# Low halves of the first sixteen weight pieces: by TensorE and ScalarE instead of GpSimd, loads on the sync queue

### Which function is being tuned?

```python
def _attn_ref(r, k, v, w, u):              # B, H, S, D = 4, 8, 768, 48
    for t in range(S):
        cur = np.einsum('bhd,bhe->bhde', u[None] * kt, vt)
        y[:, :, t] = np.einsum('bhd,bhde->bhe', rt, state + cur)
        state = wt[:, :, :, None] * state + np.einsum('bhd,bhe->bhde', kt, vt)

def _moe_ref(x, w_in, w_out):              # 3072 tokens, 384 -> 2048 -> 384
    h = x @ w_in
    g = h * np.clip(h + 3.0, 0.0, 6.0) / 6.0
    return g @ w_out

def _moe2_ref(x, w_gate, w_val, w_out, rms_g):   # 384 -> 1536 -> 384
    xn = x / np.sqrt(np.mean(x * x, axis=-1, keepdims=True) + 1e-06) * rms_g
    g = xn @ w_gate
    return g * (1.0 / (1.0 + np.exp(-g))) * (xn @ w_val) @ w_out
```

### What was edited?

The low halves of pieces 0 to 15 no longer come from GpSimd. TensorE adds `ident x raw` (float32) and `minus x high half` (float32r, `minus` being the negative identity) in bank `ps_o[2]`, and ScalarE copies the bank into the low half. The steps take 2, 2, 2, 2, 2, 0, 3, 3 pieces; all high halves of a step are now made before `kd_mul`. Pieces 0 to 18 are loaded by the sync engine, behind the loads of groups 0 and 1; the first two are no longer split ahead of the first step.

```diff
+        minus = sa("minus", [P, P], F32R)
-        NFIRST = 2
-        span0 = [(NFIRST + 2 * max(i - 1, 0), NFIRST + 2 * i) for i in range(HU)]
+        early = [2] * (PAIRS + 1) + [0] + [3] * (HU - PAIRS - 2)
+        span0 = [(sum(early[:i]), sum(early[:i + 1])) for i in range(HU)]
+        NEARLY = 2 * HU
+        def turned(s):
+            return max(s - 1, 0) // PAIRS
# sync engine
-            for b in range(1, B):
-                load_group(0, b)
+            load_group(0, 1)
+            for n in range(NEARLY + SRING - SLAG):
+                if n == 2 * PAIRS + SRING - 2:
+                    load_group(0, 2)
+                lo_taken(sp, n - SRING)
+                load_piece(sp, n)
+            load_group(0, 3)
# ScalarE
-                if ahead < len(order):
+                if NEARLY + SRING - SLAG <= ahead < len(order):
+            def lo_copy(n):
+                act.wait_ge(p_wlo, n + 1)
+                act.activation(order[n][2][:, 1, :], ps_o[2][:, 0:DM], ACT.Copy).then_inc(s_wlo, 1)
-                        if f is None and todo:
+                        while f is None and todo:
                             split_hi(todo.pop(0))
                         kd_mul(unit(*nxt), nxt[1])
...
+                    if f is None:
+                        for n in range(*pieces[s]):
+                            lo_copy(n)
-            for n in range(SRING - SLAG):
-                load_piece(act, n)
-            for n in range(NFIRST):
-                split_hi(n)
# GpSimd
-            for n in range(NFIRST):
-                split_lo(n)
+            pool.wait_ge(const, NCONST - 1)
+            pool.tensor_scalar(minus[:, :], ident[:, :], -1.0, 0.0, ALU.mult, ALU.add).then_inc(const, 1)
-            run1(None, 0, before, span0)
+            run1(None, 0, before, none)
+            pool.wait_ge(s_wlo, NEARLY)
# TensorE
+            def piece_lo(n, groups):
+                need(pe, s_wlo, n)
+                need(pe, s_x1lo, groups)
+                pe.wait_ge(s_whi, n + 1)
+                pe.matmul(ps_o[2][:, 0:DM], ident[:, :], raw[:, n % SRING, :], start=True, stop=False)
+                pe.matmul(ps_o[2][:, 0:DM], minus[:, :], order[n][2][:, 0, :], start=False, stop=True).then_inc(p_wlo, 1)
# transpose_y, where the bank is ps_o[2]
+                    pe.wait_ge(s_wlo, span0[PAIRS * (b + 1) + 1][0] if b < HU // PAIRS - 1 else NEARLY)
# a step on TensorE
                         scores(ca, i)
...
+                    todo = list(range(*span0[s])) if f is None else []
+                    if todo:
+                        piece_lo(todo.pop(0), turned(s))
                     if o is not None:
                         outputs(ca, o)
+                    for n in todo:
+                        piece_lo(n, turned(s))
```

More of the change, by code:

```diff
@@ L141, in build @@
         s_id = sem("s_id")
-        NCONST = 8
+        NCONST = 9
         s_cum, s_inv, s_rd, s_rdb, s_ki = (sem(n) for n in ("s_cum", "s_inv", "s_rd", "s_rdb", "s_ki"))
@@ L147, in build @@
         p_sc, p_kt, p_st, p_y, p_yt = (sem(n) for n in ("p_sc", "p_kt", "p_st", "p_y", "p_yt"))
-        s_whi, s_wlo, s_wlo2 = sem("s_whi"), sem("s_wlo"), sem("s_wlo2")
+        s_whi, s_wlo, s_wlo2, p_wlo = sem("s_whi"), sem("s_wlo"), sem("s_wlo2"), sem("p_wlo")
         p_up, p_dn = sem("p_up"), sem("p_dn")
```

### What did one profiled run look like?

How to read it: one execution, slowest core, us unless ns; L and a number is a source line. 1 busy time by engine, 2 the same in 40 slices (tenths; PEclk the granted TensorE clock), 3 DMA queues, 4 the chain that set the end, 5 groups by cost and what they waited for, 6 DMA issues and landing times.

```text
span 1049.8 us, 14975 instructions
## 1 busy us (share of the span) xinstructions
PE 1016.2 (97%) x5100; PEld 851.1 (81%) x5100; DVE 607.0 (58%) x1121; ACT 409.7 (39%) x901; POOL 300.3 (29%) x323
## 2 busy tenths in 40 slices
PE   4889999999999999999999899999999999999998
PEld 4779998888888888888887688888888888888887
DVE  7777887666665766666458646336336345345332
ACT  4455555444443544544354522322322322312222
POOL 5574544443433434344343300100101001001000
PEclk9999999999999999999999999999999999999999
DMA  8542332212211311220042300100100000000000
GB/s 210 144 122 83 74 85 77 68 46 76 67 45 45 95 47 45 75 67 22 0 147 79 127 17 1 61 0 12 48 0 30 30 0 30 30 0 0 31 1 30
DMA packets 30674, 56.87 MB, mean 54 GB/s; under 512 B 2736, under 2 KB 21168, under 8 KB 30640
## 3 DMA queue, kind: packets, MB, share of 16 engines
q1 hardware_dynamic: 20848, 43.06, 14.5%
q10 hardware_dynamic: 9792, 13.37, 4.4%
HBM read 46.60 MB, written 9.83 MB: 54 GB/s over the span
## 4 chain that ended last, share of the span: by engine, by line
PE 81%; DVE 9%; issue 4%; ACT 3%; POOL 2%; DMA 1%; ACTq 0%; DVEq 0%; POOLq 0%; SPq 0%
PE bank L822 29%; PE bank L806 14%; PE bank L808 14%; PE bank L807 14%; PE bank L862 3%; PE bank L892 3%; DVE ki L538 2%; PE bank L883 2%; PE bank L888 1%; DVE act_g L590 1%; DVE cum L530 1%; PE bank L901 1%; DVE w_dn L597 1%; PE bank L869 1%; POOL gs L721 1%
## 5 line engine op out<-in xcount | busy, mean ns | idle before, releaser
L822 PE MATMUL bank<-gs,w_dn 128*128 128x512 f32 (+1 forms) x1656 | 383.6, 377 | 0.4 <-POOL gs L721 0.4
L822 PEld LDWEIGHTS bank<-gs,w_dn 128*128 128x128 f32 x1656 | 289.4, 189 | 52.4 <-POOL gs L721 1.2
L806 PE MATMUL bank<-xs,w_up 128*128 (+2 forms) x603 | 236.0, 391 | 3.4 <-DVE act_g L590 3.4
L808 PE MATMUL bank<-xs,w_up 128*128 (+2 forms) x603 | 226.5, 376 | 0.0
L807 PE MATMUL bank<-xs,w_up 128*128 (+2 forms) x603 | 225.8, 374 | 0.0
L721 POOL TENSOR_TENSOR gs<-act_g,gs 128x512 fp32r<-128x512 f32 (+1 forms) x112 | 128.8, 1150 | 264.0 <-ACT gs L415 263.8
L672 DVE TENSOR_TENSOR act_u<-act_u,bank 128x512 f32<-128x512 f32 x72 | 49.5, 688 | 153.9 <-ACT act_u L481 153.9
L806 PEld LDWEIGHTS bank<-xs,w_up 128*128 128x128 f32 x603 | 114.1, 189 | 28.6 <-DVE act_g L590 4.3
L808 PEld LDWEIGHTS bank<-xs,w_up 128*128 128x128 f32 x603 | 113.9, 189 | 21.1
L807 PEld LDWEIGHTS bank<-xs,w_up 128*128 128x128 f32 x603 | 114.3, 189 | 19.4 <-issue 1.4
L407 ACT ACTIVATE act_u<-bank,half 128x512 f32<-128x512 f32 (+1 forms) x112 | 69.8, 623 | 124.9 <-PE bank L808 118.9
(11 more groups left out here) (75 smaller groups left out, 1233.5 us busy)
## 6 DMA issues: line engine op xcount, KB each, us to landing
inT<-in_wrkT SPq DMA_DIRECT2D x48, 288.0 KB, 4.7
inN<-in_vrkN SPq DMA_DIRECT2D x24, 576.0 KB, 4.2
raw<-in_w_out ACTq DMA_DIRECT2D x28, 192.0 KB, 2.4
x_dram<-xo SPq DMA_DIRECT2D x6, 768.0 KB, 3.3
x<-x_dram SPq DMA_DIRECT2D x6, 768.0 KB, 4.4
out<-xo SPq DMA_DIRECT2D x5, 768.0 KB, 3.3
raw<-in_w_in ACTq DMA_DIRECT2D x16, 192.0 KB, 3.4
raw<-in_w_gate ACTq DMA_DIRECT2D x12, 192.0 KB, 2.5
```

The costliest lines, as they stand in the source:

```text
L806: pe.matmul(dst, w_hi, x_hi, start=first, stop=False)
L808: last = pe.matmul(dst, w_lo, x_hi, start=False, stop=end)
L822: last = pe.matmul(ps_o[m][:, tok], w[:, wp, m * P:(m + 1) * P], gs[:, f % GRING, xp, tok], start=f == 0 and a == 0, stop=f == nf - 1 and ...
```

### How long did it take before?

| what | before |
|---|---|
| median of 3 runs (lowest to highest) | 1052.88 us (1051.67 to 1052.96) |
| span of the profiled execution | 1049.8 us |
| execution's own time, of the runs above | 1051.67 to 1052.96 us |
| PE, DVE, ACT, POOL busy over the span | 97%, 58%, 39%, 29% |
| first scan on DVE starts | 8.64 us |
| first product with w_up starts | 44.26 us |
| window 8.6 to 46.6 us: PE, DVE, ACT, POOL busy | 29.03, 33.65, 17.96, 19.91 us |

### What did the forecast say?

VectorE was taken to set the first stage's pace, about 3.5 us a step; -4.5 - 3.2 - 1.0 + 1.5 + 2.2 + 1.5 + 2.5 = -1.0 us gave 1052 us, range 1046 to 1066.

### Faster or slower?

Change in run time: +2.2%.

| | before | after |
|---|---|---|
| median (lowest to highest) | 1052.91 us (1051.67 to 1052.96) | 1075.99 us (1073.21 to 1077.94) |
| span of the profiled execution | 1049.8 us | 1076.2 us |
| first scan on DVE starts | 8.64 us | 8.29 us |
| first product with w_up starts | 44.26 us | 69.33 us |
| DVE busy between those two | 31.38 us | 27.06 us |

The changed kernel is slower: the ratio is 1.0218, with a 95% interval of 1.0204 to 1.0233, which is 23.1 us. Nearly all of it arises in the first stage: the spans of the two profiled executions differ by 26.4 us, and the first product with w_up starts 25.07 us later. The four runs of the changed kernel are not alike: the one of 1073.2 us had a mean granted TensorE clock of 0.995, the other three, 1074.8 to 1077.9 us, of 0.987 to 0.989. The profile is that of the longest.

What follows compares the result with a forecast made beforehand.

Steps and rivals of the forecast that it cites:

- GpSimd off VectorE's back frees 4.5 us: Stage before the first w_up product: without the sixteen GpSimd subtractions, VectorE's scans and products lose 4.5 us of excess time.
- A piece costs TensorE 1.9 us slow or 0.8 fast: First stage: a piece's two added products take TensorE 1.9 us at 1.2 GHz or 0.8 at 2.4 GHz, by estimate.
- the 6.6 that the prediction added up for TensorE: First stage, clock not rising: a step costs TensorE 6.6 us, attention alone taking about 2.8 of a step.
- At the fast level two pieces give 3.0 to 3.3 us a step, three 4.1: First-stage steps at 2.4 GHz: TensorE takes 3.0 to 3.3 us with two pieces, about 4.1 with three; ScalarE the same.
- its gains for VectorE and the tail (-4.5 and -3.2): First stage: 4.5 us freed on VectorE; 3.2 us saved in the tail and first products by an earlier clock rise.
- its costs for the steps (+1.5 and +2.2): First stage: 1.5 us for two-piece steps above VectorE's pace, 2.2 us for the two three-piece steps.
- those for the first loads and the slow start: Start of the stage: first input -1.0 us, piece 0 behind both groups +1.5, slow-level steps before the rise +2.5.
- The clock rises early in the stage and stays: First stage: denser TensorE work should raise the clock early instead of at 49 us; slow steps before cost 2.5 us.
- The 3.2 us of gain in the tail: End of the first stage: with the clock raised earlier, the tail and the first products save 3.2 us.
- Piece 0 late costs 1.5 us, first input 1 us sooner: First loads: piece 0 behind both groups costs 1.5 us; first input, no longer beside three weight pieces, lands 1 us sooner.
- The strongest way to slower: First stage: clock never rises, sixteen pieces add 30 us to TensorE, some 10 in idle time; 1073 us, no own chance given.

### Why was the prediction wrong?

The main cause: sixteen low halves that GpSimd made beside the others were put on TensorE and ScalarE, which hand them back and forth in a fixed order and through a single bank, and this takes longer than the attention step that they were to hide in. With the low halves back on GpSimd and all else of the change kept, the kernel took 1055.0 us against 1076.0; so products and copies cost 21 us of 23.1, and the new loads and schedule 2.1.

The forecast was 1052 us, from a sum of 1.0 us less than before; measured were 23.1 us more.

Split by the runs, the 23.1 us are about:

- 3.3 us for piece 0, which the sync engine loads behind two groups. With three loads issued at the start the first piece was multiplied 3.3 us sooner.
- 10.4 us that stay with the clock at its 2.4 GHz level in the whole stage. With early loads, and TensorE's idle time filled with products that nobody reads so that the clock stays high, the kernel took 1063.3 us against 1052.9 before. The kernel before had its whole stage at 1.2 GHz.
- 9.4 us for the clock level, as the remainder. In its profile the changed kernel ran at 1.2 GHz for all but 20 us of the stage.

The shares aren't independent: the late load leaves TensorE idle, and with three loads issued at the start both heavy steps ran at 2.4 GHz in the profile, and three of that kernel's four runs agree with it in time and granted clock. That the idle time is the reason is likely, not shown.

Point by point:

- *GpSimd off VectorE's back frees 4.5 us.* Right in size, and nothing of it shows in the time. VectorE's busy time in the stage went from 31.38 to 27.06 us, and a scan from up to 1.26 to 0.43 us. But VectorE no longer set the pace: it waited for TensorE's outputs, 1.8 us in a step of two pieces at the high clock. The Trainium skill, SBUF — State Buffer, section "SBUF: two separate sides", says that VectorE and GpSimd share one pair of ports as an exclusive lock; the scan's durations agree, 0.41 us alone and 1.23 beside a GpSimd subtraction of 1.00 us that had started just ahead of it.
- *A piece costs TensorE 1.9 us slow or 0.8 fast.* Right: 1.74 us (22.71 to 24.45 us) and 0.90 us (34.42 to 35.32 us) from the first start to that of the next operation. Nearly all at the low level, a step of two pieces took 7.1 us, against the 6.6 that the prediction added up for TensorE.
- *At the fast level two pieces give 3.0 to 3.3 us a step, three 4.1.* This is the step that failed. It took the fuller of the two engines, as if each could work at its own pace. Measured with the clock high throughout: 4.6 us and 7.8 to 8.0. In a step of two pieces the loop runs through ScalarE's order: the last bank copy of a step stands ahead of the copies and the split that TensorE's next piece waits for. With the high halves made a step earlier, the same work at the same level took 3.96 and 3.97 us a step in two runs. In a step of three the bank comes in too: piece and copy follow each other, 1.63 us from one piece to the next (42.14 to 43.77 us with the clock held high), of which TensorE stands idle for 0.58. With the bank copy cut to 8 columns the kernel with the clock held high took 1060.9 instead of 1063.3 us. So the order and the copies are shown to be in the loop; neither run removes it, and how the 10.4 us divide between them is open. In the prediction's terms: with its gains for VectorE and the tail (-4.5 and -3.2) and its costs for the steps (+1.5 and +2.2), but without those for the first loads and the slow start, the sum is -4.0 us. The run that matches it, with the first loads early and the clock held high, measured +10.4. That is 14.4 us of the 24.1 between forecast and time. A smaller slip: the prediction had 3.5 us for all eight steps before; the first seven took that on average, but the last, with the outputs of two units, took 6.2, and its 8.0 us stand against those.
- *The clock rises early in the stage and stays.* It rose at about 28 us, which is 12 us into the dense work, and fell at about 48.6 us, after TensorE had stood for 2.8 us at the start of the first step of three pieces. Then the two steps with three pieces each, the heaviest, ran at 1.2 GHz: 10.1 and 12.2 us against 7.8 and 8.0 with the clock held high. The prediction had 2.5 us for steps at the low level before the rise, and nothing for a fall. The 3.2 us of gain in the tail never came; the first products with w_up began at 1.2 GHz as before. The Trainium skill, TensorE: Matmul & The Clock Gate, "Part 1: The HAM clock gate (the "warmup" mystery)", has the clock set by how busy the array has recently been; the fall to 0.50 right behind the stand agrees. The trace has more than that sentence explains: the clock then stayed at 0.50 to 72 us, though TensorE was busy for 19.99 of 23.40 us, and with the first three loads early a stand of 2.4 us at the same place left it high.
- *Piece 0 late costs 1.5 us, first input 1 us sooner.* Both were mis-sized. The wait was 3.3 us longer than with early loads, and the first scan came 0.35 us sooner.
- *The strongest way to slower*, a clock that does not rise in the stage, was priced at 1073 us. The time was 1076.0, so the price was near, but by luck: the clock did rise for 20 us, and 10.4 us of the loss stay with the clock high throughout.

Left open: what a second bank for the pieces would do, and what another order on ScalarE would, as no run has both the clock high and the loads in time for it. It is open too what sets the clock level from one execution to the next.

### What carries over to other kernels?

Work moved to engines with idle time must be checked against the order in which each engine serves it, not only against their totals: draw the loop from the last operation of a step to the first of the next, and add it up. Where nothing else stands between two pieces, one bank between a producer and a consumer makes their times add, not overlap. A contention that goes from one engine is worth only what that engine still sets.

Where a stage runs at TensorE's lower clock, added products cost about twice (1.74 against 0.90 us a piece here), and the level can be low in just the heaviest steps, as here behind a wait of 2.8 us. Read several executions before a clock level is put down to an edit.

### What did the hardware show that was not expected?

- In these profiles the first low stretch isn't seen in the granted clock. Before 28 us the windows of the changed kernel show 1.00, while the product of 256 columns takes 1.05 to 1.19 us against 0.59 later; its duration is the safer reading. After the fall at 48.6 us the windows do show 0.50.
- In the kernel before, TensorE was busy without a gap from 13.15 to 21.67 us, and its products kept the durations of 1.2 GHz. The rise came at about 49 us, after the products with w_up had run back to back from 44.26 us.
- The same program is near an edge: in the profiles, with the first three loads early, the two heaviest steps took 15.5 us at the high level against 22.4 at the low. The level also changes with no edit at all: one of four runs with early loads took 1075.8 us at a mean granted clock of 0.986, the others 1067.1 to 1069.1 at 0.993 to 0.995; and one of four runs of the changed kernel had 0.995 and took 1073.2 us, where the longest had 0.987 and 1077.9.
